# Routing searches with all 128 columns and rows, whole refills of the first stage, and routing keys prepared in two parts

## The diff under test

The diff acts in five places:

- In the attention each refill of rk is one transfer of all 128 partitions instead of two of 48. In the first chunk VectorE does ks and rs of the second chunk earlier and the decays later.
- at_least, okays and passed have 128 columns or rows, zeroed ahead of time; the counting matmuls load 128 columns of at_least instead of 63, 31 or 32, and the narrowing matmuls use 128 rows.
- The keys of the 20 tiles known before the last dense block's end are prepared while that block ends; those of the last 4 tiles follow between the parts of the first find, which has three parts.
- The numbering releases its matmuls in two parts. In slot 2 an order of its own (late) is used, and some products of the slot before stand elsewhere.
- In the last slot the last three tiles of the down products are ordered by output block.

```diff
@@ sync: refill @@
-                for lo, _ in HEADS:
-                    eng.dma_start(rk[lo:lo + D, c % SLOTS, :, :], rk_t[g + SLOTS, lo:lo + D, :, :]).then_inc(a_rk[c % SLOTS], 16)
+                load(rk, rk_t, g + SLOTS, c % SLOTS, a_rk)
@@ vector: first chunk @@
             turned_powers()
-            decays()
+            decay()
+            prep_ks(0, 1)
+            prep_rs(0, 1)
             sum_own(0, 1)
             eng.wait_ge(c_f, 16)
             masked_scores(0, 0)
-            prep_ks(0, 1)
-            prep_rs(0, 1)
+            decays()
             sum_own(0, 2)
@@ vector: end of the last dense block @@
-                low_parts(tb + before, logits, final)
+                if final:
+                    low_parts(tb + before, lambda f: [logits(i) for i in range(f, f + (2 if f == FT - 2 else 1))], True)
+                    known_keys()
+                else:
+                    low_parts(tb + before, logits)
                 add(tb + before, tb, final)
-                if final:
-                    logits(FT - 1)
+            def known_keys():
+                eng.wait_ge(l_dv, 2 + FT * (NTB - 1))
+                step(eng.tensor_scalar(keys[:, KNOWN, :], keys[:, KNOWN, :], 0.0, None, ALU.add))
+                highest(KNOWN)
...
+            def new_keys():
+                eng.wait_ge(l_lg, 1)
+                step(eng.tensor_scalar(keys[:, NEW, :], ps[:, 1, 0:TPB * E2].rearrange("p (j e) -> p j e", e=E2), 0.0, None, ALU.add))
+                highest(NEW)
+                prefer(NEW)
+                split_keys(raw, NEW)
+
+            prefer(KNOWN)
+            split_keys(raw, KNOWN)
+            find(0, 0)
@@ vector: find @@
+                cuts = CUTS[0 if isinstance(s, int) and s == 0 else 1]
+                for first, end in zip(cuts, cuts[1:]):
+                    eng.tensor_tensor(at_least[:, first:end, 0:k], key[:, first:end].unsqueeze(2).to_broadcast([P, end - first, k]),
+                                      cands.unsqueeze(1).to_broadcast([P, end - first, k]), ALU.is_ge).then_inc(r_ge, 1)
+                    if isinstance(s, int) and s == 0 and t == 0 and end == CUTS[0][-2]:
+                        new_keys()
@@ vector: slot 2 @@
+                if late:
+                    low_part(s - 1, 0)
+                    place(s)
+                    low_part(s - 1, 1)
+                    spots(0, 18)
+                    low_part(s - 1, 2)
+                    spots(18, TILES)
+                    find(s + 1, 0)
@@ tensor: counts, narrowed @@
-                    m = eng.matmul(ps[0:k, 3, 0:E2], at_least[:, j, 0:k], pref[:, j, :], start=(j == 0), stop=(j == TILES - 1))
+                    m = eng.matmul(ps[:, 3, 0:E2], at_least[:, j, :], pref[:, j, :], start=(j == 0), stop=(j == TILES - 1))
...
-                    m = eng.matmul(to, units[0:k, u, :], passed[0:k, u:u + 1].to_broadcast([k, to.shape[-1]]),
+                    m = eng.matmul(to, units[:, u, :], passed[:, u:u + 1].to_broadcast([P, to.shape[-1]]),
                                    start=(t == 2 and u == 0), stop=(u == t))
@@ tensor: slot 2 @@
+            LATE = [(2, 1)] * STEPS
...
+                if late:
+                    products(s - 1, 0, 4)
+                    ranks(s)
+                    products(s - 1, 4, 19)
+                else:
+                    products(s - 1, 0, 10)
                 numbers(s)
...
             ties(2)
-            ranks(2)
-            with eng.Fori(2, E2 - 2) as s:
+            around(2, late=True)
+            with eng.Fori(3, E2 - 2) as s:
                 around(s)
@@ tensor: last slot @@
-            products(E2 - 1, 0, KC * (2 * FT - 2))
+            s = E2 - 1
+            products(s, 0, KC * (2 * FT - 3))
+            down_part(s, FT - 3, 0)
+            down_part(s, FT - 3, 1)
             for b in range(QB):
-                down_part(E2 - 1, FT - 2, b)
-                down_part(E2 - 1, FT - 1, b)
+                if b == QB - 1:
+                    down_part(s, FT - 3, b)
+                down_part(s, FT - 2, b)
+                down_part(s, FT - 1, b)
```

More of the change, by code:

```diff
@@ L95, in layered_mixture_kernel @@
         pref = new("pref", [P, TILES, E2], bf16)
-        at_least = new("at_least", [P, TILES, 64], bf16)
+        at_least = new("at_least", [P, TILES, P], bf16)
         units = new("units", [P, STEPS, P], bf16)
@@ L100, in layered_mixture_kernel @@
         minus = new("minus", [P, 1], bf16)
-        okays = new("okays", [64, E2], bf16)
-        passed = new("passed", [64, STEPS], bf16)
+        okays = new("okays", [P, 2, E2], bf16)
+        passed = new("passed", [P, STEPS], bf16)
         taken = new("taken", [P, TILES])
@@ L180, in layered_mixture_kernel @@
         lower_key, left = beside(7, 384, TILES), beside(7, 408, 1)
-        past, far, low = beside(3, 80, TILES), beside(3, 104, TILES), beside(3, 128, TILES)
+        past, far, low = beside(3, 80, TILES), beside(3, 104, TILES), beside(7, 416, TILES)
         jp = beside(3, 160, 2 * TILES)
@@ L262, in layered_mixture_kernel @@
         NS = NC - 1
+        CUTS = ((0, 8, 18, TILES), (0, JH, TILES))
         block = ctx.enter_context(nc.Block())
@@ L461, in _ @@
             prep_own(0, 2)
-            eng.wait_ge(a_set, 3)
             def sequence(n, last=False):
@@ L471, in sequence @@
                     if c < NS:
+                        eng.wait_ge(a_set, 3)
                         eng.wait_ge(a_sm, n * NS + c + 2)
@@ L588, in _, with decay, decays @@
             eng.tensor_copy(pow_ks[:], pow_k).then_inc(a_pk, 1)
-            def decays():
+            def decay():
                 last = steps_w[:, :, CH // 2]
                 step(eng.tensor_tensor(sq[:, 1, :], last, last, ALU.mult))
+            def decays():
                 for lo, i in HEADS:
@@ L607, in prep_ks @@
                 slot, par, g = c % SLOTS, c % 2, n * NC + c
-                eng.wait_ge(a_rk[slot], (n * (NC // SLOTS) + c // SLOTS) * 32 + 16)
+                eng.wait_ge(a_rk[slot], (n * (NC // SLOTS) + c // SLOTS) * 16 + 16)
                 eng.wait_ge(a_sc, g + 1)
@@ L667, in tables @@
                     eng.memset(minus[:], -1 / P)
+                    eng.memset(at_least[:, 0:TILES // 2, :], 0.0)
+                if f == 5:
+                    eng.memset(at_least[:, TILES // 2:TILES, :], 0.0)
+                    eng.memset(okays[:], 0.0)
+                    eng.memset(passed[:], 0.0)
                     eng.memset(taken_p, 0.0)
@@ L760, in logits, with per_token, per_expert, highest @@
                     last.then_inc(l_dv, 1)
-                low_parts(tb + before, logits, final)
-                add(tb + before, tb, final)
-                if final:
-                    logits(FT - 1)
+                if final:
[3 more added lines that the diff above has]
+                    low_parts(tb + before, logits)
+                add(tb + before, tb, final)
+            KNOWN = slice(0, TILES - TPB)
+            NEW = slice(TILES - TPB, TILES)
+            def per_token(x):
+                return x.unsqueeze(2).to_broadcast([P, x.shape[1], E2])
+            def per_expert(x, here=slice(0, TILES)):
+                return x.unsqueeze(1).to_broadcast([P, here.stop - here.start, E2])
+            gt, tie = flags[:, 0, :], flags[:, 1, :]
+            def highest(here):
+                step(eng.tensor_reduce(raw[:, here], keys[:, here, :], AX.X, ALU.max))
+            def prefer(here):
+                step(eng.tensor_tensor(val[:, here, :], keys[:, here, :], per_token(raw[:, here]), ALU.is_equal))
+                step(eng.tensor_tensor(val[:, here, :], val[:, here, :], per_expert(prio_p, here), ALU.mult))
+                step(eng.tensor_reduce(code[:, here], val[:, here, :], AX.X, ALU.max))
+                step(eng.tensor_tensor(pref[:, here, :], val[:, here, :], per_token(code[:, here]), ALU.is_equal))
+            def split_keys(x, here=slice(0, TILES)):
+                x = x[:, here].bitcast(i32)
+                step(eng.tensor_scalar(bits[:, 0, here], x, 31, 0x7fffffff, ALU.arith_shift_right, ALU.bitwise_and))
+                step(eng.tensor_tensor(bits[:, 1, here], x, bits[:, 0, here], ALU.bitwise_xor))
+                halves = bits[:, 1, here].bitcast(i16).rearrange("p (t h) -> p t h", h=2)
+                step(eng.tensor_scalar(upper_key[:, here], halves[:, :, 1], 2.0 ** 15, None, ALU.add))
+                eng.tensor_scalar(lower_key[:, here], halves[:, :, 0].bitcast(u16), 2.0 ** -16, None, ALU.mult)
+            def known_keys():
+                eng.wait_ge(l_dv, 2 + FT * (NTB - 1))
+                step(eng.tensor_scalar(keys[:, KNOWN, :], keys[:, KNOWN, :], 0.0, None, ALU.add))
+                highest(KNOWN)
             with eng.Fori(1, NTB - 1) as tb:
@@ L769, in _, with find @@
             last_expert(NTB - 1, True)
[L770 to L786, removed]
+            def find(s, t):
+                k = WIDTHS[t]
+                key, skip = (upper_key, key2)[t >= 3], k % 2
```

(87 more changed lines are left out.)

## The computation

```python
# attention: B, H, S, D = 4, 8, 768, 48
for t in range(S):
    kt, vt, rt = (k[:, :, t], v[:, :, t], r[:, :, t])
    cur = np.einsum('bhd,bhe->bhde', u[None] * kt, vt)
    y[:, :, t] = np.einsum('bhd,bhde->bhe', rt, state + cur)
    state = w[None, :, :, None] * state + np.einsum('bhd,bhe->bhde', kt, vt)
# first mixture: N, D, E, F = 3072, 384, 4, 1024
for e in range(E):
    h = np.maximum(x @ w1[e], 0.0)
    out += p[:, e:e + 1] * (h @ w2[e])
# second mixture: N, D, E, F = 3072, 384, 8, 1024
cap = N // E
logits = x @ w_gate
order = np.argsort(-logits.flatten())
for idx in order:
    tok, e = (int(idx) // E, int(idx) % E)
    if assigned[tok] >= 0 or counts[e] >= cap:
        continue
    assigned[tok] = e
    counts[e] += 1
for e in range(E):
    mask = assigned == e
    out[mask] = np.maximum(x[mask] @ w1[e], 0.0) @ w2[e]
```

## Baseline

| what | value |
|---|---|
| median of 3 runs | 1253.67 us (1251.51 to 1257.47) |
| the profiled execution's own time | 1252.23 us |
| its span | 1250.0 us |
| busy: TensorE, VectorE, ScalarE, GpSimd | 1188.4, 539.1, 307.3, 372.8 us |
| attention, 25 to 100 us: TensorE busy | 66.2 us of 75 |
| last dense block's end and first search, 925 to 950 us: TensorE busy, granted clock | 10.94 us of 25, 0.52 |
| second search and first products, 950 to 975 us: TensorE busy, granted clock | 15.86 us of 25, 0.53 |
| first and second slot, 975 to 1000 and 1000 to 1050 us: TensorE busy | 23.33 of 25, 45.67 of 50 us |
| third to fifth slot, 1050 to 1150 us: TensorE busy | 99.4 us of 100 |

### Its profile

How to read it: one execution, slowest core, us unless ns; L and a number is a source line. 1 busy time by engine, 2 the same in 40 slices (tenths; PEclk the granted TensorE clock), 3 DMA queues, 4 the chain that set the end, 5 groups by cost and what they waited for, 6 DMA issues and landing times.

```text
span 1250.0 us, 22527 instructions
## 1 busy us (share of the span) xinstructions
PE 1188.4 (95%) x8458; PEld 1074.5 (86%) x8458; DVE 539.1 (43%) x1361; ACT 307.3 (25%) x667; POOL 372.8 (30%) x302
## 2 busy tenths in 40 slices
PE   5888999999999999999999999999974989999997
PEld 5777999999999999999999999999973878888997
DVE  8887312222222222222212226676756666665411
ACT  5775111111111111111111111111111233333552
POOL 6878200004400001700000520000003456666884
PEclk9988999999999999999999999999985989999999
DMA  8994200001200000300000010000003333333531
GB/s 259 269 258 125 82 0 0 0 0 38 63 1 0 0 0 0 101 0 0 0 0 0 0 51 25 25 25 25 26 26 120 121 102 108 120 125 102 172 106 38
DMA packets 27687, 78.53 MB, mean 63 GB/s; under 512 B 4000, under 2 KB 7456, under 8 KB 27520
## 3 DMA queue, kind: packets, MB, share of 16 engines
q1 hardware_dynamic: 24576, 68.57, 18.4%
q0 software_dynamic: 3072, 9.44, 2.3%
HBM read 68.56 MB, written 9.44 MB: 62 GB/s over the span
## 4 chain that ended last, share of the span: by engine, by line
PE 85%; DVE 6%; POOL 4%; issue 2%; DMA 2%; ACT 0%; SPq 0%; DVEq 0%; POOLq 0%; ACTq 0%
PE ps L1085 26%; PE ps L1087 25%; PE ps L1086 25%; PE ps L1182 3%; DMA rkv<-rkv_tok 2%; POOL w_lo L509 1%; PE ps L1035 1%; PE ps L1046 1%; PE ps L1196 1%; DVE at_least L849 1%; PE ps L1230 1%; PE ps L1062 1%; DVE onehot L827 1%; POOL ruk L440 0%; POOL out L498 0%
## 5 line engine op out<-in xcount | busy, mean ns | idle before, releaser
L1085 PE MATMUL ps<-w_hi,h_hi 128*128 128x384 f32 x960 | 327.9, 342 | 0.0
L1087 PE MATMUL ps<-w_hi,h_lo 128*128 128x384 f32 x960 | 322.9, 336 | 0.0
L1086 PE MATMUL ps<-w_lo,h_hi 128*128 128x384 f32 x960 | 322.0, 335 | 0.0
L711 DVE SCALAR_TENSOR_TENSOR h_lo<-ps,h_hi 128x512 fp32r<-128x512 f32 x192 | 132.9, 693 | 423.9 <-ACT h_hi L373 423.9
L1085 PE MATMUL ps<-xs,w_hi 128*128 (+2 forms) x768 | 295.4, 385 | 0.9 <-POOL w_lo L434 0.4
L1087 PE MATMUL ps<-xs,w_lo 128*128 (+2 forms) x768 | 293.3, 382 | 0.0
L1086 PE MATMUL ps<-xs,w_hi 128*128 (+2 forms) x768 | 292.9, 381 | 0.0
L373 ACT ACTIVATE h_hi<-ps 128x512 fp32r<-128x512 f32 x192 | 115.1, 600 | 676.0 <-PE ps L1087 676.0
L432 POOL TENSOR_TENSOR w_hi<-w_raw,zero_t 128x768 fp32r<-128x768 f32 x26 | 38.2, 1468 | 513.0 <-PE ps L1087 513.0
L1085 PEld LDWEIGHTS ps<-w_hi,h_hi 128*128 128x128 f32 x960 | 180.3, 188 | 7.0
L1086 PEld LDWEIGHTS ps<-w_lo,h_hi 128*128 128x128 f32 x960 | 180.3, 188 | 6.2
(11 more groups left out here) (155 smaller groups left out, 1002.9 us busy)
## 6 DMA issues: line engine op xcount, KB each, us to landing
w_raw<-experts SPq DMA_DIRECT2D x96, 384.0 KB, 3.4
rkv<-rkv_tok SPq DMA_DIRECT2D x24, 576.0 KB, 6.4
rk<-rk_t SPq DMA_DIRECT2D x42, 192.0 KB, 5.2
x_rows<-x_tok SPq DMA_DIRECT2D x6, 768.0 KB, 3.5
rk<-rk_t SPq DMA_DIRECT2D x3, 512.0 KB, 7.2
wg_b<-w_gate_rows SPq DMA_DIRECT2D x1, 1536.0 KB, 6.3
xg<-x_rows,idx POOLq DMA_INDIRECT x24, 3.3
out<-yo,idx POOLq DMA_INDIRECT x24, 2.6
```

Source lines behind the costliest of these rows:

```text
L711: eng.scalar_tensor_tensor(out=h_lo[:, f % SLOTS, :], in0=ps[:, 4 + f % SLOTS, :], scalar=0.0, in1=h_hi[:, f % SLOTS, :].bitcast(fp32), op ...
L1085: eng.matmul(out, a_hi, b_hi_, start=first, stop=False)
L1086: eng.matmul(out, a_hi, b_lo_, start=False, stop=False)
L1087: return eng.matmul(out, a_lo, b_hi_, start=False, stop=last)
```

## Timing with the edit

The edit saved 3.4% of the run time.

The changed kernel takes 1215.22 us (median of 4 runs, 1213.96 to 1216.22) against 1254.45 us for the kernel before beside it. The ratio is 0.966 with a 95% interval of 0.9618 to 0.9702. All runs compared here are fast ones, but for the single run with 127 columns, whose state is not known. The two profiled spans (from the first to the last instruction) are 1212.0 and 1250.0 us, so 38.0 us are to be found in the traces.

The account below looks back on a forecast made before the run. Each of four stretches had its own limit: loads bound the attention, TensorE the steady slots. Gains summed to about 19 us, lowered to 16 us for other engines' limits, giving 1238 us, range 1229 to 1247 us.

Parts of the forecast that it names:

- 0.9 us a slot, 3.6 us in four slots; the searches before them give about 2.5 us more: Steady slots and earlier searches: cheaper counting matmuls save 0.9 us a slot, 3.6 us in four, about 2.5 us before them.
- the sum of 19 us: Whole kernel: all gains together about 19 us, lowered to 16 us because some would meet another engine's limit.
- the earlier searches: Searches before the four steady slots: cheaper counting, with numbering in two parts included, gives about 2.5 us.
- slot 2's order: Slot 2: the new order fills part of the 4.3 us that TensorE idles from 1000 to 1050 us, gaining 1.5 us.
- Whole refills: Attention: 128-partition transfers of rk move 345 GB/s instead of 273, so most waits for rkv go, gaining 8 us.
- The first chunk's order: Start of the attention: reordering VectorE's work in the first chunk gains 1 us.
- The first search: Between last logits and first find: preparing most keys early hides most of the find's 1.71 us, gaining 2.5 us.
- The tail: Last slot: the new order of the last down products gains less than 0.5 us.
- The other side: Attention: rate stays 273 GB/s, refills add 10 us, a low clock takes the rest, ending near 1261 us; slower 0.04.

## Afterwards

### Why the kernel gained more than twice what was predicted

The main cause of the outcome is the width of the routing's small matmuls. With the old columns and rows put back in the changed kernel it took 1238.4 us instead of 1215.2, and its span grew by 24.2 of the 38.0 us gained; the new columns and rows alone, put into the kernel before, took 16.1 us off its span. Some of this is time in which the lower granted clock lasted longer, as said below. The prediction was 1238 us, in a range of 1229 to 1247: the direction was right, the size was not.

- **The step that failed: "0.9 us a slot, 3.6 us in four slots; the searches before them give about 2.5 us more".** This is the term for the routing's small matmuls. It priced the counting matmuls by the duration of their groups (0.87 and 0.69 us against 0.60 us) and left the rest of the slot as it was. A steady slot in fact went from 36.0 to 33.0 us, and the stretch of the steady and last slots gained 9.7 us. Half of a slot's 3.0 us is in the counts: beside the shorter groups, the first product behind each went from 0.38 to 0.29 us. The other half is in the narrowing matmuls, for which the prediction had no term at all. With those rows alone put back the kernel took 1224.7 us and a slot 34.5 us: a narrowing matmul of 63 rows takes 0.12 us instead of 0.03 us amid full products, and the product behind it 0.38 instead of 0.28 us. Both figures stood in the chain before the change. The 3 us that were taken off the sum of 19 us, for limits of other engines, made the forecast smaller still.
- **What the two parts of the cost are.** With 127 columns instead of 128 the product behind a count took 0.28 us, as if the count were full, but the 24 counts took 1.37 us. So passing between full matmuls and those of 63, 31 or 32 rows or columns costs about 0.09 us on each side. Apart from that, a matmul with 127 columns of weights is slow, 57 ns against 25 ns with all 128, and at 63 columns a group of 24 takes 0.87 us against 0.60 us. That run was a single one; its trace shows the difference group by group.
- **Slots 0 to 2 were undersized.** The prediction had 2.5 us for the earlier searches and 1.5 us for slot 2's order; the stretch that holds them gained 11.1 us. In this stretch the widths are worth 12.7 us in the changed kernel, but 5.6 us put into the kernel before. TensorE's granted clock, which the prediction left out, goes with most of that difference. It was at its lower level for 14.2 us of this stretch in the changed kernel and for 32.5 us with the old widths put back; for 23.0 us in the kernel before and 30.3 us with the widths alone. At 0.37 us lost for each (an estimate: with the refills split again, this stretch ran 5.7 us longer at the lower level and took 2.1 us more), the widths are worth 6 to 8 us in either kernel. Why the lower level lasts as long as it does in each kernel stays open.
- **Slot 2's order: its reason failed.** It was to fill idle time of TensorE. With the old order put back in the changed kernel, the span is 3.5 us longer. But TensorE idles 8.2 us in this stretch with it and 8.1 us with the new order: the 2.4 us taken out of the wait for slot 2's ranking come back as waits in the next slot. What differs is the clock, at its lower level for 26.0 against 14.2 us. That the order gained more than the 1.5 us forecast was luck as far as the forecast goes.
- **The attention: mechanism right, one term too small.** Whole refills were to give 8 us by their rate; with the split put back the kernel took 1225.5 us, and the attention and dense mixture together lost 6.9 us (whether because a transfer has 48 partitions or because there are two was not separated). Equal code took 902.2 to 905.0 us up to there in five kernels, so that figure is good to some 2 us. The first chunk's order was put at 1 us, and 5.2 us of that stretch are left for it. In the kernel before, TensorE idled 3.59 us ahead of the second group of scores, because VectorE prepared it only behind the first masks. Now both groups follow one another, and by the fourth group the changed kernel is 3.3 us ahead (21.98 against 25.31 us), with the refills split 2.7 us. The first two groups take 2.1 us each where later ones take 1.2 us, so an early start moves slow work forward. The other 2 us of the 5.2 are no more than the spread, and the order was not run by itself. The granted clock does not explain this stretch: in the kernel before it was at its lower level for 13.7 us of it, and with the widths alone, where the attention is the same, for 3.4 us, yet the stretch took 917.1 us there against 916.3 us.
- **The first search: right.** From the last low part of the dense mixture to the first judging, 15.6 us (916.26 to 931.86) became 13.1 us (904.14 to 917.19), 2.5 us as predicted. With the old widths put back it is 13.2 us, so the preparation in two parts makes it. Up to the second search the gain is 5.0 us, of which the widths make 1.5 us by the run with the old ones put back; how the rest divides between preparation and numbering in parts was not run.
- **The tail: right.** Less than 0.5 us was forecast for the order of the last products; from the last numbering to the end, 72.1 us became 71.5 us, and 72.0 us with the widths alone.
- **The other side did not come.** That the rate would stay at 273 GB/s was the strongest rival. The rate rose to 339 GB/s with whole refills, though they carry a third more bytes of rk.

### What to carry to other kernels

Where small matmuls are woven between full ones, look at the step behind each of them in the chain of waits, not only at the small group: 0.38 us where an equal neighbour has 0.28 us was a price of the shape here. Fill rows and columns to all 128 with zeros where TensorE is the limit: here the zeroing cost no more than the spread of runs (917.1 against 916.3 us ahead of the routing), and putting the old shapes back lost 24.2 of 38.0 us. Stopping at 127 columns would have been worse than 63: a slot took 37.6 us against 36.0 us. Where the DMA engines are full, try whole tiles of 128 partitions even if a quarter of the rows is padding; here it gave about 7 us. And when an order of work is changed to fill idle time, add up the idle time behind it too: here a wait of 2.4 us only moved to the next slot, and the gain went with the clock.

### What the runs showed of the hardware

A bf16 matmul of 8 columns, weights loaded each time, takes 25 ns with 128 columns of weights and 57 ns with 127. A step to 63 rows and back amid full products costs about 0.09 us each way. Transfers of 48 partitions moved 255 GB/s in a window where whole ones moved 339 GB/s with engines no less busy. The packets of rkv, whole in both, took 252 and 193 ns there. In the kernel before, the granted clock was at 1.2 GHz, half of its upper level of 2.4 GHz, for 48 us from 926 us on, and for 7 us each at 73, 100 and 1015 us. In the changed kernel it was so for 41 us from 914 us on. In both it came within 0.2 us of the end of the last dense block's work on TensorE. TensorE had been busy all of the 25 us up to 925 us in the kernel before, and all of the microsecond from 911 to 912 us and 0.99 us of the next in the changed one. Near the end of both it fell again, when TensorE had nothing left to do.
